# Smaller array tiles for the scores and the state product of a linear attention, with a packed state

**Profile.** How to read it: one execution, slowest core, us unless ns; L and a number is a source line. 1 busy time by engine, 2 the same in 40 slices (tenths; PEclk the granted TensorE clock), 3 DMA queues, 4 the chain that set the end, 5 groups by cost and what they waited for, 6 DMA issues and landing times.

```text
span 462.4 us, 8435 instructions
## 1 busy us (share of the span) xinstructions
PE 451.8 (98%) x3358; PEld 359.1 (78%) x3358; DVE 225.2 (49%) x399; ACT 184.6 (40%) x342; POOL 49.5 (11%) x52
## 2 busy tenths in 40 slices
PE   6999999999899999999999999999999999999997
PEld 6898889898743257778888888888888888888885
DVE  1554736565371047666544454445444544454442
ACT  1223333333212076655544454444444444454442
POOL 2535425253010000000000000000000000000000
PEclk9999999999999999999999999999999999999999
DMA  8999999999989995000200020002000200020002
GB/s 300 309 410 394 407 369 414 401 373 403 341 303 390 426 378 220 1 0 0 93 0 2 0 91 0 0 0 91 0 0 0 91 0 0 0 91 1 0 1 91
DMA packets 17453, 73.88 MB, mean 160 GB/s; under 512 B 1936, under 2 KB 2192, under 8 KB 12944
## 3 DMA queue, kind: packets, MB, share of 16 engines
q1 hardware_dynamic: 17136, 72.69, 40.7%
q10 hardware_dynamic: 288, 0.77, 0.5%
HBM read 67.16 MB, written 6.29 MB: 159 GB/s over the span
## 4 chain that ended last, share of the span: by engine, by line
PE 96%; DMA 2%; ACT 1%; DVE 0%; issue 0%; SPq 0%; ACTq 0%
PE bank L643 57%; PE bank L386 6%; PE bank L411 5%; PE bank L619 5%; PE bank L398 4%; PE bank L549 3%; PE bank L579 3%; PE bank L436 3%; PE bank L427 2%; PE bank L445 2%; DMA ring<-in_qkv_dram 2%; PE bank L514 1%; PE bank L456 1%; PE bank L611 1%; PE bank L451 1%; PE bank L604 1%
## 5 line engine op out<-in xcount | busy, mean ns | idle before, releaser
L643 PE MATMUL bank<-whi,ghi 128*128 128x512 f32 x384 | 151.0, 394 | 0.0
L643 PE MATMUL bank<-whi,glo 128*128 128x512 f32 x384 | 149.0, 389 | 0.0
L643 PE MATMUL bank<-wlo,ghi 128*128 128x512 f32 x384 | 149.0, 389 | 0.0
L962 DVE TENSOR_TENSOR gf<-bank,sg 128x512 f32<-128x512 f32 x96 | 66.3, 691 | 67.5 <-ACT sg L771 67.2
L969 DVE TENSOR_TENSOR glo<-gf,ghi 128x512 fp32r<-128x512 f32 x96 | 66.5, 693 | 64.9 <-ACT ghi L688 64.9
L771 ACT ACTIVATE sg<-bank 128x512 f32<-128x512 f32 x96 | 57.3, 597 | 80.3 <-PE bank L619 80.3
L688 ACT ACTIVATE ghi<-gf 128x512 fp32r<-128x512 f32 x96 | 60.8, 633 | 66.9 <-DVE gf L962 66.9
L643 PEld LDWEIGHTS bank<-whi,ghi 128*128 128x128 f32 x384 | 72.1, 188 | 18.7 <-issue 2.4
L643 PEld LDWEIGHTS bank<-wlo,ghi 128*128 128x128 f32 x384 | 72.1, 188 | 15.2 <-issue 0.5
L643 PEld LDWEIGHTS bank<-whi,glo 128*128 128x128 f32 x384 | 72.1, 188 | 15.1
L817 DVE TENSOR_TENSOR probs<-bank,dmask 128x512 f32<-128x512 f32 x48 | 30.9, 686 | 29.6 <-PE bank L386 29.6
(11 more groups left out here) (99 smaller groups left out, 312.4 us busy)
## 6 DMA issues: line engine op xcount, KB each, us to landing
ring<-in_qkv_dram SPq DMA_DIRECT2D x44, 512.0 KB, 7.2
w1a<-in_w_dram SPq DMA_DIRECT2D x16, 1024.0 KB, 9.2
w<-in_w_dram SPq DMA_DIRECT2D x11, 1024.0 KB, 9.8
out_dram<-ot SPq DMA_DIRECT2D x24, 256.0 KB, 2.1
w<-in_w_dram SPq DMA_DIRECT2D x10, 512.0 KB, 7.6
win<-in_w_in_dram SPq DMA_DIRECT2D x4, 1024.0 KB, 13.4
wraw<-in_w_out_dram SPq DMA_DIRECT2D x4, 1024.0 KB, 13.3
ring<-in_qkv_dram SPq DMA_DIRECT2D x4, 256.0 KB, 7.2
```

What stands on the lines that cost most here:

```text
L643: last = pe.matmul(bank[:, 4 + j, :], left[:, f % 4, P * j:P * j + P], right, start=(f == 0 and i == 0), stop=(f == FT2 - 1 and i == 2))
L962: nc.vector.tensor_tensor(gf[:, f % 2, :], bank[:, f % 2, :], sg[:, f % 2, :], ALU.mult).then_inc(gf_ready, 1)
```

**Starting point.**

- time, median of 3 runs: 464.61 us (463.74 to 465.34)
- time of the profiled execution: 464.29 us
- its span in the profile: 462.4 us
- TensorE (PE) busy: 451.8 us, 98%
- VectorE (DVE) busy: 225.2 us, 49%
- ScalarE (ACT) busy: 184.6 us, 40%
- scores (L386): 384 records, 28.8 us, mean 291 ns
- product with the state (L398): 160 records, 22.4 us, mean 283 ns
- sum over the chunk (L411): 384 records, 26.9 us, mean 284 ns
- state's sum (L427): 320 records, 12.7 us
- store of the state (L829): 40 operations, 16.9 us, mean 422 ns
- DMA, one chunk of the ring: two transfers of 512 KB
- DMA, one piece of w1: 1024 KB, 16 of them

**Reference program.**

```python
def attention(q, k, v):                       # 4 batches, 8 heads, 768 tokens, head size 64
    gamma = 1.0 - 2.0 ** (-5.0 - np.arange(H))
    for t in range(S):
        state = gamma[None, :, None, None] * state + np.einsum('bhd,bhe->bhde', k[:, :, t], v[:, :, t])
        y[:, :, t] = scale * np.einsum('bhd,bhde->bhe', q[:, :, t], state)
    return y

def soft_moe(x, phi, w1, w2):                 # x: 3072 tokens x 512; 8 experts of 4 slots
    logits = x @ phi
    d = softmax(logits, over tokens)          # 1e-9 added to the sum
    slot_input = d.T @ x
    slot_out[e] = relu(slot_input[e] @ w1[e]) @ w2[e]
    c = softmax(logits, over slots)
    return c @ slot_out

def gated_mlp(x, w_in, w_out):                # 512 -> 2048 -> 512
    h = x @ w_in
    return (h / (1.0 + np.exp(-1.702 * h))) @ w_out

out = gated_mlp(soft_moe(attention(q, k, v)))
```

**Patch.** The scores of a head are computed as two 64x64 tiles, by halves of the keys' tokens, in place of one 64x128 tile. The state is kept as 64 columns for each pair, without the two zero blocks, and the product with it becomes eight 64x64 matmuls, for which y's heads are laid out differently: two half banks, of which each holds the lower or the upper heads of the pairs. The store of the state becomes one operation of VectorE where there were two, the transposes write their columns in the order that the new layout needs, and phi is loaded in four pieces to fit it. The sum of the slots' inputs moves from bank 2 to bank 5, which it shares with the transposes, and the waits follow that.

```diff
--- before.py
+++ after.py
@@ -15,6 +15,7 @@
 
 
 from contextlib import ExitStack
+from itertools import product
 
 import numpy as np
 
@@ -86,7 +87,7 @@
         xT = at("xT", [2, KT, P], MISC + 40960)
         dmask = at("dmask", [2, PAIRS, P], MISC + 45056)
         qtab = at("qtab", [PAIRS, P], MISC + 49152)
-        state = at("state", [PAIRS, P], MISC + 51200)
+        state = at("state", [PAIRS, DH], MISC + 51200)
 
         hT = [at("hT_low", [E // 2, FT1, SLOTS], base + 12288),
               at("hT_high", [E // 2, FT1, SLOTS], base + 8 * SLOT + 8192)]
@@ -150,8 +151,9 @@
         def heads(i):
             return bank[:, i, :].rearrange("p (h t) -> p h t", h=4)
 
-        ps_y, ps_state, ps_x = heads(3), heads(4), bank[:, 5, :]
-        ps_lt, ps_l, ps_slin = bank[:, 6, 0:P], bank[:, 6, P:P + SLOTS], bank[:, 2, :]
+        ps_y = bank[:, 2:4, 0:2 * P].rearrange("p j (i t) -> p j i t", i=2)
+        ps_state, ps_x = bank[:, 4, 0:PAIRS * DH].rearrange("p (h d) -> p h d", h=PAIRS), bank[:, 5, :]
+        ps_lt, ps_l, ps_slin = bank[:, 6, 0:P], bank[:, 6, P:P + SLOTS], bank[:, 5, :]
 
 
         qk_in = [sem(f"qk_in{i}") for i in range(3)]
@@ -234,6 +236,10 @@
             kT = r[:, 512:1024].rearrange("p (h t) -> p h t", h=PAIRS)
             return qT, kT, r[:, 1024:1536], r[:, 1536:2048]
 
+        def y_head(i, c, j):
+
+            return 2 * c + i, ps_y[64 * c:64 * c + 64, j, i, :]
+
         @block.sync
         def _(sp):
 
@@ -272,7 +278,10 @@
                 load_kv(g)
                 if g == 1:
                     sp.dma_start(qtab[:], qtab_d).then_inc(qtab_in, 16)
-                    sp.dma_start(phis[:], phi).then_inc(phi_in, 16)
+                    for j in range(2):
+                        for c in range(2):
+                            sp.dma_start(phis[64 * c:64 * c + 64, 2 * j:2 * j + 2, :],
+                                         phi[64 * j:64 * j + 64, 2 * c:2 * c + 2, :]).then_inc(phi_in, 16)
                 if g > 2:
                     for i in range((g - 3) * 16 // 21, (g - 2) * 16 // 21):
                         load_w1(i)
@@ -382,20 +391,24 @@
                 if g > 0:
                     pe.wait_ge(probs_ready, 2 * g)
                 for p in range(PAIRS):
-                    for j in range(2):
-                        last = pe.matmul(heads(j)[:, p, :], kT[64 * j:64 * j + 64, p, :],
-                                         qT[64 * j:64 * j + 64, p, :], start=True, stop=True)
-                        if p == PAIRS - 1:
-                            last.then_inc(scores_ready, 1)
+                    for half in range(2):
+                        at_s = slice(64 * half, 64 * half + 64)
+                        for j in range(2):
+                            last = pe.matmul(heads(j)[at_s, p, :], kT[64 * j:64 * j + 64, p, at_s],
+                                             qT[64 * j:64 * j + 64, p, :], start=True, stop=True)
+                            if p == PAIRS - 1 and half == 1:
+                                last.then_inc(scores_ready, 1)
 
             def y_from_state(g):
 
                 b, c = divmod(g, CH)
                 pe.wait_ge(xT_stored, g)
-                pe.wait_ge(state_stored, 10 * b + 2 * c)
+                pe.wait_ge(state_stored, 5 * b + c)
                 pe.wait_ge(qd_ready, 5 * b + c)
-                for p in range(PAIRS):
-                    pe.matmul(ps_y[:, p, :], state[:, p, :], qd[:, g % 2, p, :], start=(p == 0), stop=False,
+                for i, c, j in product(range(2), repeat=3):
+                    p, to = y_head(i, c, j)
+                    r = slice(64 * j, 64 * j + 64)
+                    pe.matmul(to, state[r, p, :], qd[r, g % 2, p, :], start=(i == 0), stop=False,
                               skip_group_check=True)
 
             def y_from_chunk(g):
@@ -405,12 +418,11 @@
                 pe.wait_ge(probs_ready, 2 * g + 2)
                 if c == 0 and g > 0:
                     pe.wait_ge(xT_stored, g)
-                for p in range(PAIRS):
-                    for j in range(2):
-                        h = 2 * p + j
-                        last = pe.matmul(ps_y[64 * j:64 * j + 64, p, :], v[:, 64 * h:64 * h + 64],
-                                         probs[:, g % 2, j, p, :], start=(c == 0 and p == 0), stop=(p == PAIRS - 1),
-                                         skip_group_check=True)
+                for i, j, half in product(range(2), repeat=3):
+                    p, to = y_head(i, half, j)
+                    h = 2 * p + j
+                    last = pe.matmul(to, v[:, 64 * h:64 * h + 64], probs[:, g % 2, j, p, :],
+                                     start=(c == 0 and i == 0), stop=(i == 1), skip_group_check=True)
                 last.then_inc(yT_done, 1)
 
             def state_sum(g):
@@ -418,13 +430,13 @@
                 v = unit(g)[3]
                 pe.wait_ge(kd_ready, 5 * b + c + 1)
                 if c == 0 and b > 0:
-                    pe.wait_ge(state_stored, 10 * b)
+                    pe.wait_ge(state_stored, 5 * b)
                 for p in range(PAIRS):
                     for j in range(2):
 
                         r = slice(64 * j, 64 * j + 64)
                         at_h = slice(P * p + 64 * j, P * p + 64 * j + 64)
-                        last = pe.matmul(ps_state[r, p, r], kd[:, (5 * b + c) % 2, at_h], v[:, at_h],
+                        last = pe.matmul(ps_state[r, p, :], kd[:, (5 * b + c) % 2, at_h], v[:, at_h],
                                          start=(c == 0 and p == 0), stop=True, skip_group_check=True)
                 last.then_inc(statesum_done, 1)
 
@@ -433,7 +445,8 @@
                 if g > 0:
                     pe.wait_ge(x_stored, g)
                 for k in range(KT):
-                    last = pe.transpose(ps_x[:, P * k:P * k + P], xT[:, g % 2, k, :], ident)
+                    two = ps_x.rearrange("p (c i j d) -> p i j c d", c=2, i=2, j=2)[:, k % 2, k // 2]
+                    last = pe.transpose(two, xT[:, g % 2, k, :], ident)
                 last.then_inc(xpose_done, 1)
 
             def logits_parts(g):
@@ -467,13 +480,14 @@
                     max_transpose(b - 1)
                 if b > 0 and c == 3:
                     max_row(b - 1)
-                if b > 0 and c == 4:
-                    x_transpose(g - 2)
                 if c > 0:
                     y_from_state(g)
+                if b > 0 and c == 4:
+                    pe.wait_ge(acc_stored, b)
+                    x_transpose(g - 2)
                 if g == 1:
                     pe.wait_ge(small_in, 16)
-                    pe.wait_ge(phi_in, 16)
+                    pe.wait_ge(phi_in, 64)
                 if g > 0 and not (b > 0 and c == 3):
                     x_transpose(g - 1)
                 if g > 1:
@@ -503,9 +517,7 @@
 
 
                 pe.wait_ge(d_exp, b + 1)
-                pe.wait_ge(x_stored, 6 * b + 6)
-                if b > 0:
-                    pe.wait_ge(acc_stored, b)
+                pe.wait_ge(x_stored, 6 * b + 8 if b < B - 1 else TILES)
                 work = [(c, half, c) for half in range(2) for c in range(4)]
                 work += [(c, half, 2 * half + c - 4) for half in range(2) for c in range(4, CH)]
                 for c, half, j in work:
@@ -517,7 +529,7 @@
                 last.then_inc(slin_done, 1)
 
             pe.wait_ge(zeroed, 1)
-            keep_clock(10, state[:, 0, :])
+            keep_clock(10, state[:, 0:2, :].rearrange("p h d -> p (h d)"))
             scores(0)
             for g in range(TILES):
                 step(g)
@@ -690,7 +702,7 @@
             def store_yT(g):
 
                 act.wait_ge(yT_done, g + 1)
-                copy(xT[:, g % 2], ps_y).then_inc(xT_stored, 1)
+                copy(xT[:, g % 2].rearrange("p (j i) t -> p j i t", j=2), ps_y).then_inc(xT_stored, 1)
 
             def store_x(g):
                 act.wait_ge(xpose_done, g + 1)
@@ -824,13 +836,8 @@
                     dve.wait_ge(small_in, 16)
                     dve.wait_ge(zeroed, 1)
                 dve.wait_ge(statesum_done, 5 * b + c + 1)
-                for j in range(2):
-                    r = slice(64 * j, 64 * j + 64)
-                    nc.vector.tensor_tensor(state[r, :, r], ps_state[r, :, r],
-                                            stab[r, c, :].unsqueeze(2).broadcast_to([DH, PAIRS, DH]),
-                                            ALU.mult).then_inc(state_stored, 1)
-
-
+                nc.vector.tensor_tensor(state[:], ps_state, stab[:, c, :].unsqueeze(2).broadcast_to([P, PAIRS, DH]),
+                                        ALU.mult).then_inc(state_stored, 1)
 
             def token_max(b):
                 dve.wait_ge(l_stored, 6 * b + 6)
```

**Forecast.** TensorE was taken to bound the attention, with DMA nearly at its limit; 8.6 us saved less 0.7 lost gave about 8, cut by DMA to 5, so 464.6 us became 459.6, range 455 to 466.

**Effect.** The edit cost 1.3% of the run time.

The kernel takes 470.54 us (median of 4 runs, 467.76 to 472.18) against 464.18 us (463.46 to 465.34) before: a ratio of 1.0129, 95% interval 1.0073 to 1.0184. It is slower by about 1.3%, small but clear of the spread, where a gain of 5 us was forecast. The profiled execution took 469.89 us, with a span of 468.1 us.

A forecast was written before the change was run, and what follows sets the result against it.

The forecast's parts named there:

- TensorE never stops: In the 24 attention steps TensorE is the limit, busy 20.00 of 20 us, with a full step taking 4.60 us.
- The work of TensorE: In the attention, TensorE's matmul changes together were to save about 8 us.
- the state product 8.6 us less: In 20 attention steps, eight 64x64 matmuls take 0.56 us instead of 0.99, saving about 0.43 us each, 8.6 us.
- the scores 0.7 us more: In 24 attention steps, 16 records of 1.09 us become 32 taking 1.12, losing 0.03 us each, 0.7 us.
- the transposes, which I had put at no change: In the attention steps, TensorE's transposes were to change nothing in the time.
- DMA as a limit on data: In the attention, 1.85 MB a step at 424 GB/s allows 4.36 us, so only some 5 us is gained.
- The other side: In the attention, small-tile records cost 45 ns: scores lose 8.4 us, state product saves 5.4; 467.6 us, slower 0.17.

**Why the prediction was wrong.**

**The main cause.** TensorE ran out of instructions. Here they were themselves loaded by DMA during the run: q8 moved 26 packets of 16 KB in the changed kernel, and of two stops 256 instructions apart each had one more of them landed before it. The change raises the matmuls and weight loads of a full attention step from 140 to 188 and shortens the step from 4.60 to 4.04 us, so that 46 instead of 30 are wanted in a microsecond, while the DMA engines are full with the attention's inputs and w1, the first weights of the expert stage (377 GB/s, share 0.99). TensorE then stopped in the middle of groups at ten places, each a multiple of 256 instructions from the others, with up to 1.4 us of idle time, and went on 1.28 to 1.47 us after the next block had landed. With the loads of w1 moved behind the attention, and the same instructions, one stop of 0.5 us was left. Lined up instruction by instruction with that run, the changed kernel loses 10.0 us at its ten stops. Without them the change is the gain that it was meant to be: from the second scores of the attention to the last, 95.3 us with w1 moved, where the kernel before took 101.0 (110.75 - 9.78) and the changed kernel 105.8.

**The step that failed** is the first one, "TensorE never stops" in the attention, taken as if it had to stay so: the fetch of instructions stood in the sum at nothing, without a reason, and it cost 10.0 us. I asked whether the data would come in time for a faster TensorE, and not whether its instructions would, although I had counted that the scores go from 16 to 32 records. I booked that doubling as array time only. The page before had the line to ask with: 22 blocks of instructions on a DMA queue of their own; the kernel after has 26.

**The work of TensorE** was sized fairly. I expected 8 us less: the state product 8.6 us less, the scores 0.7 us more. With w1 moved behind the attention, the state product's time to the next group sums to 12.2 us where it was 19.3, 7.1 less (8.0 without the stop that is left); that of the last 21 scores to 20.4 where it was 22.9, 2.5 less, not more. Against that the transposes, which I had put at no change, rose from 11.1 to 14.7 us. Most of it is that the change puts two transposes back to back once in each of three batches: the second must wait for ScalarE's store of the first, 0.78 us each time, 2.3 us in all, where the state product stood between them before. The sum is about 6 us, and the attention became 5.7 us shorter.

**DMA as a limit on data** did not show. I cut the gain from 8 to 5 us because a shorter step would ask for more than the 424 GB/s seen elsewhere. With the state product in small tiles and the scores as before, a full step took 4.26 us, shorter than the 4.36 that I had worked out, TensorE did not wait for the attention's inputs after the first steps, and the kernel's 462.32 us (ratio 0.9948, 0.9925 to 0.9971) passed the attention's 1.9 us to the end. But the mean of that kernel's 22 steps from the second scores on was still 4.48 us (4.59 in the kernel before). Whether the data would hold up the whole change, at 95.3 / 22 = 4.33 us a step with w1 between the loads (427 GB/s by my 1.85 MB a step), was not tested, since the stops came first. What DMA held up was the 0.43 MB of instructions.

**The other side** was named with 467.6 us and a chance of 0.17, for a wrong reason: that a record of a small tile costs 45 ns. Away from the stops it cost 29 to 33 ns in the scores and 34 to 38 ns in the state product, and the scores in small tiles alone left the time where it was, at 0.9985 (0.9969 to 1.0001). That the time came out on that side, 470.5 us, is no credit to that reasoning.

**What is left.** Each part alone has no loss, at 36.6 (state product) and 37.9 (scores) matmuls and weight loads in a microsecond in a full step; both together want 46 and are starved. Where between the two the limit lies was not tried, nor whether smaller or fewer bulk transfers would do as well as moving them. The clock took a small part: in the changed kernel the granted clock was still 0.50 from 13 to 16 us, where the kernel before had 0.96 and the run with w1 moved 1.00, and against that run it cost 1.3 us. From 9 to 13 us TensorE had been busy 2.97 us, 3.22 in the kernel before and 3.00 with w1 moved; why the clock rose later is not shown. From 5 to 25 us the mean granted clock was 0.83 to 1.00 in the profiled runs of all these kernels.

**What to carry to other kernels.**

In this case smaller tiles saved array time and multiplied instructions: with w1 moved the state product took 66.25 - 65.70 = 0.55 us in place of 0.99, and a full step had 188 matmuls and weight loads in place of 140. The instructions came by DMA like the weights, in packets of 16 KB on q8, and beside the loads of w1 they came late at ten places, 10.0 us in all. Before such a change, work out instructions in a microsecond against what the kernel now sustains (46 against 30 here), above all where bulk loads run beside it: from 25 to 105 us, with the same instructions, there were nine stops where DMA moved 377 GB/s and none where it moved 234.

What gave the starved instruction stream away here were stops of TensorE in the middle of a group, with no releaser, each a multiple of 256 instructions from the others, and all ending 1.28 to 1.47 us after a packet had landed on q8. Where a trace has idle time without a releaser, count the instructions between the stops, and see whether each ends at the same distance from the landing of a packet on a queue of instructions.

When two halves of a change are each harmless and together cost time (ratios 0.9948 and 0.9985 alone, 1.0129 together), look for what they share, not for a fault in either.

**What the runs showed of the hardware.**

- The rates fit four 64x64 tiles side by side: 32 records of the scores took 0.92 us when the small-tile state product followed, 29 ns each, where the whole-array state product took 0.99 us for 8 records of the same 128 columns, 124 ns each. In the kernel with the scores alone, where a whole-array product followed, the scores took 1.04 us: by the difference, an estimate, the step from small tiles to the whole array cost about 0.12 us at that place.
- The transposes fit this: four of them took 0.44 us behind the whole-array state product, and 0.49 us behind smaller tiles, both in the kernel before (behind its scores) and after. No run isolates the cause.
- Instruction blocks did not come late because of their own transfer: it took about 1 us in every kernel (0.88 to 1.1 us in the attention of the changed one; with w1 moved, single ones up to 1.7). The delay lay before it. From the first instruction of a block to the start of the packet with the next one, 3.7 to 5.6 us passed at the stops of the changed kernel, and with w1 moved, behind 25 us, 3.1 us at most. With the transfer of 1 us and the 1.3 us from landing to use, that makes an estimated 6.0 to 7.9 us for each block, and the 256 instructions of one last 5.5 us at 46 in a microsecond. The landings before two stops one block apart were indeed 6.0 to 7.9 us apart; with w1 out of the way they came as close as 3.3 us.
- No instruction of a new block ran sooner than 1.2 us after the block had landed, in any attention of the six kernels.
